# The order of one attention pair on TensorE: turned y ahead of the turned f, and both k transposes in one run

**Profiler page.** One profiled execution on the slowest core, in us unless ns is written; L12 is line 12 of the kernel. 1 busy time (PEld: TensorE's weight loads), 2 busy tenths in 40 slices (PEclk: granted clock), 3 DMA queues, 4 the chain that ended last, 5 costly groups with the idle time before them and its releaser, 6 DMA issues.

```text
span 661.7 us, 15544 instructions
## 1 busy us (share of the span) xinstructions
PE 622.9 (94%) x4919; PEld 584.4 (88%) x4920; DVE 429.1 (65%) x929; ACT 313.6 (47%) x526; POOL 179.7 (27%) x218
## 2 busy tenths in 40 slices
PE   7999999999459999999999999995989999999997
PEld 6888888888359999999999999994989999999997
DVE  6887998989538484756565665745655556447752
ACT  3576677776223444343434343432643535436640
POOL 8322225434540013313131415054211010111111
PEclk9999999999769999999999999997999999999999
DMA  9999968651237072736252645512577455465610
GB/s 154 148 201 205 212 125 170 144 116 57 91 132 257 7 272 66 253 95 218 76 211 75 230 142 167 205 57 96 164 269 233 137 192 168 142 236 179 207 37 25
DMA packets 145114, 102.08 MB, mean 154 GB/s; under 512 B 106319, under 2 KB 135994, under 8 KB 145072
## 3 DMA queue, kind: packets, MB, share of 16 engines
q1 hardware_dynamic: 137904, 88.81, 50.1%
q0 software_dynamic: 7168, 12.73, 5.3%
HBM read 80.26 MB, written 30.68 MB: 168 GB/s over the span
## 4 chain that ended last, share of the span: by engine, by line
PE 79%; DVE 10%; issue 5%; DMA 3%; ACT 1%; POOL 1%; SPq 1%; DVEq 0%; POOLq 0%
PE bank_a L1084 7%; PE bank_a L1085 7%; PE bank_a L1086 7%; PE banks_y L1095 4%; PE banks_y L1094 4%; PE banks_y L1093 4%; PE bank_b L870 2%; PE bank_b L1084 2%; PE banks_y L948 2%; PE bank_b L1085 2%; PE bank_b L1086 2%; PE banks_y L940 2%; PE banks_s L927 2%; PE banks_s L1106 2%; PE bank_b L1093 2%
## 5 line engine op out<-in xcount | busy, mean ns | idle before, releaser
L1555 DVE TENSOR_TENSOR w_lo<-raw_w,w_hi 128x768 fp32r<-128x768 f32 x128 | 115.0, 951 | 32.7 <-ACT w_hi L1243 32.7
L1243 ACT ACTIVATE w_hi<-raw_w 128x768 fp32r<-128x768 f32 x128 | 99.1, 836 | 9.9 <-issue 9.9
L1084 PE MATMUL bank_a<-x_hi,w_hi 128*128 128x384 f32 (+2 forms) x288 | 97.7, 339 | 1.7 <-DVE x_lo L1892 0.7
L1085 PE MATMUL bank_a<-x_lo,w_hi 128*128 128x384 f32 (+2 forms) x288 | 95.4, 331 | 0.0
L1086 PE MATMUL bank_a<-x_hi,w_lo 128*128 128x384 f32 (+2 forms) x288 | 95.3, 331 | 0.0
L748 POOL DMA_INDIRECT sorted_rows<-row_send,slot_idx x32 | 34.0, 1062 | 186.0 <-DVE slot_idx L1881 178.5
L758 POOL DMA_INDIRECT out<-row_send,out_idx x24 | 24.4, 1016 | 167.3 <-DVE row_send L1950 154.0
L1084 PEld LDWEIGHTS bank_a<-x_hi,w_hi 128*128 128x128 f32 x288 | 54.1, 188 | 6.8 <-issue 4.1
L1452 ACT ACTIVATE h_hi<-bank_a 128x384 fp32r<-128x384 f32 (+1 forms) x48 | 21.6, 450 | 72.5 <-PE bank_a L1086 72.5
L1085 PEld LDWEIGHTS bank_a<-x_lo,w_hi 128*128 128x128 f32 x288 | 54.2, 188 | 0.6
L1086 PEld LDWEIGHTS bank_a<-x_hi,w_lo 128*128 128x128 f32 x288 | 54.1, 188 | 0.7
(11 more groups left out here) (299 smaller groups left out, 1530.5 us busy)
## 6 DMA issues: line engine op xcount, KB each, us to landing
raw_w<-in_moe_w SPq DMA_DIRECT2D x30, 1536.0 KB, 7.4
sorted_rows<-pad_row SPq DMA_DIRECT2D x9, 582.0 KB, 3.9
raw_f<-in_f_logit SPq DMA_DIRECT2D x32, 144.0 KB
raw_k<-in_k SPq DMA_DIRECT2D x32, 144.0 KB, 3.9
raw_q<-in_q SPq DMA_DIRECT2D x32, 144.0 KB, 4.3
raw_v<-in_v SPq DMA_DIRECT2D x32, 144.0 KB, 3.7
xs<-sorted_rows SPq DMA_DIRECT2D x10, 388.0 KB, 3.8
xs<-sorted_rows SPq DMA_DIRECT2D x6, 582.0 KB, 4.5
```

The source lines that it names most:

```text
L1084: pe.matmul(bank, hi, x_hi[:, kd, 0:size], start=(kd == 0), stop=False)
L1085: pe.matmul(bank, hi, x_lo[:, kd, 0:size], start=False, stop=False)
L1243: act.activation(w_hi[:, sl, :], raw_w[:, sl, :], ACT.Copy).then_inc(w_split_hi, 1)
L1555: dve.tensor_tensor(w_lo[:, sl, :], raw_w[:, sl, :], w_hi[:, sl, :].bitcast(F32), ALU.subtract).then_inc(w_split_lo, 1)
```

**Timings so far.**

- time, median of 3: 664.22 us (663.78 to 667.77)
- the profiled execution: 663.45 us, span 661.7 us
- mean granted TensorE clock: 0.975
- busy share: TensorE, its weight loads, VectorE, ScalarE, GpSimd: 94%, 88%, 65%, 47%, 27%
- chain that ended last: TensorE, VectorE, issue, DMA: 79%, 10%, 5%, 3%

**Task.**

```python
def _attn_ref(q, k, v, f_logit):
    f = 1.0 / (1.0 + np.exp(-f_logit))
    for t in range(S):
        state = f[:, :, t, :, None] * state + np.einsum('bhd,bhe->bhde', k[:, :, t], v[:, :, t])
        y[:, :, t] = np.einsum('bhd,bhde->bhe', q[:, :, t], state)

def _moe_ref(x, expert_emb, tau, w1, w2):      # 8 experts, 384 -> 1024 -> 384
    expert_idx = np.argmax((xn @ en.T) / tau, axis=1)     # xn, en: normalised rows
    out[mask] = gate_w[mask, None] * (np.maximum(x[mask] @ w1[e], 0.0) @ w2[e])

def _moe2_ref(x, w_skip, w_gate, w1, w2):      # rows with x @ w_skip <= 0 pass through
    return x + gate_w * expert(x)
```

**Change tried.** In the second half of pair g TensorE now turns the y of pair g - 1 first, then f of pair g + 2, then transposes k_up of pair g + 1 and raw k of pair g + 2 in one run, and only then multiplies the second half of the scores with v. Raw k's transposes stood at the start of the next pair before, behind those products. They wait for the reads of the turned y of pair g - 1, which has only just been written. ScalarE copies the turned rows ahead of the exponential of f.

```diff
+            def turn_next_k(g):
+                pe.wait_ge(qk_in[1 - g % 2], 64 * ((g + 1) // 2 + 1))
+                if g > 1:
+                    pair_read(g - 2)
+                transpose_raw(raw_k[1 - g % 2], tr_k, tk_ready)
+
             def pair_head(b, hp, last):
-                def turn_next_k():
-                    pe.wait_ge(qk_in[1 - par], 64 * ((HP // 2) * b + (hp + 1) // 2 + 1))
-                    if g > 1:
-                        pair_read(g - 2)
-                    transpose_raw(raw_k[1 - par], tr_k, tk_ready)
-                if not last and g > 0:
-                    turn_next_k()
...
                 if g == 0:
                     pe.wait_ge(kup_ready, 1)
-                    turn_next_k()
+                    turn_next_k(0)
...
                 from_scores(par, 0)
+                if g > 0 and not last:
+                    if g == 1:
+                        pe.wait_ge(emb_t_copied, 1)
+                    pe.wait_ge(kup_ready, g + 2)
+                    turn_pair(g - 1)
                 pe.wait_ge(score_copied, 2 * g + 2)
                 if f_next:
-                    if g == 1:
-                        pe.wait_ge(emb_t_copied, 1)
                     pe.wait_ge(f_in[par], 32 * ((HP // 2) * b + hp // 2 + 2))
                     transpose_raw(raw_f[par], tr_f, tf_ready)
-                if g > 0 and not last:
-                    pe.wait_ge(kup_ready, g + 2)
-                    turn_pair(g - 1)
                 if not last:
                     turn_k(g + 1)
+                if g + 2 < PAIRS:
+                    turn_next_k(g + 1)
                 pe.wait_ge(score_masked, 2 * g + 2)
                 from_scores(par, 1).then_inc(y_ready, 1)
...
# ScalarE
+                if g > 0 and not last:
+                    copy_rows(g - 1)
                 if f_next:
                     forget_exp(g + 2)
-                if g > 0 and not last:
-                    copy_rows(g - 1)
```

**Forecast.** TensorE was taken to bound the attention pairs, with VectorE nearly as full. 15.1 us of exposed exponential less 1.3 us of saved switches and 2.7 us of state scan waits gave 664.2 + 11.1 = 675.3 us, between 672 and 678.

**After the run.** Change in run time: +1.9%.

| | before | after |
|---|---|---|
| time, median | 664.43 us (663.78 to 667.77, 6 runs) | 677.43 us (676.40 to 678.31, 6 runs) |
| the profiled execution, its span | 663.45 us, 661.7 us | 676.40 us, 674.7 us |
| mean granted TensorE clock | 0.975 | 0.98 |

The ratio is 1.0189 (95% interval 1.0172 to 1.0207): the change makes the kernel 13.0 us slower.

The account below looks back on a forecast made before the run.

Parts of the forecast that it names:

- 1.16 us would be laid open in each of 13 pairs: k_up's transposes directly behind f's in banks_s, pairs 1 to 13: the exponential of f no longer hidden, 15.1 us.
- ScalarE's copy of the rows, put ahead, adds nothing: ScalarE's copy of turned rows ahead of the exponential: done before f's last transpose, so no added time.
- one run of 128x128 transposes less saves up to 0.1 us per pair: TensorE's attention pairs: the run of 128x128 transposes is left once less per pair, 1.3 us given back in all.
- TensorE's 2.7 us of waiting for VectorE's state scan vanish: VectorE gets 1.1 us more per pair and its logits earlier, so TensorE's five state scan waits, 2.7 us, should vanish.
- the new wait for the logits falls in the time of the exponential: Ahead of raw k's transposes: the new wait for the logits is covered by the exponential's time; no term in the sum.
- The forecast of 11.1 us: Net loss in the attention, all on the path: 15.1 - 1.3 - 2.7 us.

**Why the prediction was right.**

The main cause: with y turned ahead of f, k_up's transposes come directly behind f's on TensorE, into the same PSUM banks, and must wait until ScalarE has taken the exponential of f. In 13 pairs TensorE waits 0.99 us each by the profile, 12.9 us in all, where it did not wait before. With the order kept and only f turned into another bank, the distance from f to k_up's transposes fell from 1.81 to 0.69 us and the kernel took 669.6 instead of 677.4 us (before: 664.3). With f ahead of y again and only the one run of k transposes kept, that wait was gone and the kernel took 671.5 us; there raw k's transposes waited 0.60 us per pair for the logits of y instead.

Point by point:

- That 1.16 us would be laid open in each of 13 pairs, read from pair 0, which turns no y and had this order already: right. From f's start to k_up's transposes it is 1.81 us after and 0.71 before, so 1.10 us, 14.3 us in all against the 15.1 forecast. Pair 0 read 1.87 us, and does so after the change too (1.86): there f stands behind products with v and not behind y.
- That ScalarE's copy of the rows, put ahead, adds nothing: right. With the exponential put ahead again, it started at the same 0.85 us behind f's transposes, and the kernel took 681.0 us, more and not less.
- That one run of 128x128 transposes less saves up to 0.1 us per pair: right for the two groups of k, which take 0.13 us less. (In the kernel before, the same six transposes take 0.71 us for f, with another such group behind them, and 0.81 us for raw k, with products behind them.) But the prediction missed two terms of the same size. The turned y, now the first of the run, takes 1.43 us instead of 1.32. And the products with v now stand directly ahead of the first scores, so that ScalarE's copy of their y (0.81 us) is no longer hidden behind raw k's transposes: the k·v products, which write y's bank, come 0.11 us later. Each costs 1.4 us in all. With raw k's transposes back in the next pair that second 0.11 us was gone, their saving too, and the kernel took 677.8 us, against 677.4 with the change.
- That TensorE's 2.7 us of waiting for VectorE's state scan vanish: right in the mechanism, no such wait is left; what came back is a little less. The 2.7 us are the row of the weight loads; the row of the matmuls has 1.7. From the first to the last of the 13 pairs TensorE needed 128.34 us before. Thirteen times 9.60 and three times 0.39 us for the ranks are 125.97, so 2.4 us were waits, 2.1 of them ahead of the products with the state.
- That the new wait for the logits falls in the time of the exponential: right in that nothing of it is seen in the change. But it would hardly be seen without the exponential either: with f in another bank raw k's transposes came at most 0.42 us late, 1.3 us in all 13 pairs, since f's transposes stand between y's turning and them. Only with f ahead of y was it 0.60 us in every pair.

The sum as measured: 13 x (1.10 + 0.11 - 0.13 + 0.11), which is 15.5 us, less 2.4 us, gives 13.1 us; the 13 pairs take 13.2 us more, and the two times differ by 13.0. The forecast of 11.1 us was 1.9 us short: 2.8 us are the two terms that it left out, the longer turned y and the wait for the copy of y, and 0.3 us the smaller return from the state scan; against that stand 0.8 us less from the exponential and 0.4 us more from the k transposes. The time lies in the range, 0.6 us below its upper end. The mechanism was right; that the time still fell in the range is in part luck, for without the two errors that went the other way the same sum gives 678.6 us.

In the kernel with f in another bank 5.3 us remain over the kernel before. Its profiled execution has 4.6 us more in the attention. Pair 0 takes 11.05 instead of 10.00 us: f waits 1.0 us there for VectorE's read of its new bank, and the next products with the state 1.1 us for the scan. The 13 pairs behind it take 131.91 instead of 128.34 us: 9.75 instead of 9.60 us each where nothing waits, 2.0 us, and 4.0 instead of 2.4 us of waits. What lies behind the attention in that execution was not traced.

**What to carry to other kernels.**

When two groups of TensorE write one PSUM bank and another engine reads it between them, the work that stands between the groups is what hides that read; before moving it away, look at whose wait it was covering. A pair, a tile or a first round in which the covering work is missing shows the price in the trace beforehand: here pair 0 showed the wait for the exponential and pair 14 the longer turned y, each in a single row. Moving a transpose into an earlier run also moves its own wait, for a bank just written (0.60 us per pair for raw k's transposes with f ahead of y), and uncovers the copy that it used to hide (0.11 us per pair for the copy of y).

**What the runs showed that was not expected.**

The wait for the exponential made the pairs regular. Of the 13 distances between the starts of their products with the state, ten are 10.79 to 10.80 us and the three with ranks 11.18 to 11.19; before, they ran from 9.60 to 10.50 us, since VectorE, which also works on the routing in some of the pairs, held TensorE up there. An engine that was nearly full vanished as a limit once the other lost 1.2 us per pair. When the wait was removed by turning f into another bank, TensorE's waits for VectorE came back at once.
